# Reordering the ScalarE and VectorE queues at the seam between two feed-forward stages

### What is the reference?

```python
def _moe_ref(x, w_in, w_out):            # d_ff 2048
    h = x @ w_in
    sp = np.where(h > 20.0, h, np.log1p(np.exp(np.minimum(h, 20.0))))
    g = h * np.tanh(sp)
    return (g @ w_out).astype(np.float32)

def _moe2_ref(x, w_in, w_out, g_ln):     # 2304 tokens, 512 -> 1024 -> 512
    h = x @ w_in
    h_max = np.max(h, axis=-1, keepdims=True)
    e = np.exp(h - h_max)
    sm = e / (np.sum(e, axis=-1, keepdims=True) + 1e-09)
    solu = h * sm
    mu = np.mean(solu, axis=-1, keepdims=True)
    var = np.mean((solu - mu) ** 2, axis=-1, keepdims=True)
    ln = (solu - mu) / np.sqrt(var + 1e-06) * g_ln
    return (ln @ w_out).astype(np.float32)
```

### What does the change do?

Only the order of calls in two engines' lists is changed; no operation is added, removed or altered. On ScalarE the first `copy_p1` and `tokens_high(1)` come before all `weights_two_out`, and the table load comes behind that `copy_p1`. `square(1)` comes before `high2(0)`, and `square(2)` and `high2(1)` come before `out_copy(0)`. On VectorE the `low_out` calls are grouped in another way, with the last two before `make_c12(0)` and the two maxima, and `low2(0)` comes behind `make_c21(1)`, `variance(1)` and `make_c12(1)`.

```diff
--- before.py
+++ after.py
@@ -995,15 +995,11 @@
 
             for n in range(EARLY, NPR):
                 weights_two_in(n)
+            copy_p1(0)
             nc.scalar.preload_act_table_set("natural_log_exp_and_others")
+            tokens_high(1, 0, NPR)
             act.wait_ge(ld_g, 16)
-            for c in range(2):
-                weights_two_out(c)
-            copy_p1(0)
-            for c in range(2, 4):
-                weights_two_out(c)
-            tokens_high(1, 0, NPR)
-            for c in range(4, F2 - 2):
+            for c in range(F2 - 2):
                 weights_two_out(c)
             evict_last(KD // 2)
             evict_last(0)
@@ -1013,14 +1009,14 @@
             softmax(0)
             softmax(1)
             square(0)
+            square(1)
             high2(0)
-            square(1)
             tokens_high(2, 0, NPR)
             softmax(2)
             softmax(3)
+            square(2)
+            high2(1)
             out_copy(0)
-            high2(1)
-            square(2)
             copy_p1(2)
             square(3)
             out_copy(1)
@@ -1295,23 +1291,21 @@
 
             for n in range(EARLY, NPR):
                 low_in(n)
-            for c in range(2):
-                low_out(c)
             add_p6(0)
-            for c in range(2, 4):
+            for c in range(3):
                 low_out(c)
             make_c11(0)
             add_p7(0)
-            low_out(4)
+            for c in range(3, F2 - 2):
+                low_out(c)
             make_c22(0)
             add_p5(0)
             make_c21(0)
-            low_out(5)
+            low_out(F2 - 2)
+            low_out(F2 - 1)
             make_c12(0)
             softmax_max(0)
             softmax_max(1)
-            for c in range(F2 - 2, F2):
-                low_out(c)
             add_p6(1)
             solu(0)
             make_c11(1)
@@ -1321,10 +1315,10 @@
             add_p5(1)
             layernorm(0)
             solu(1)
+            make_c21(1)
+            variance(1)
+            make_c12(1)
             low2(0)
-            make_c21(1)
-            make_c12(1)
-            variance(1)
             layernorm(1)
             softmax_max(2)
             softmax_max(3)
```

### What did one profiled run look like?

The page is one execution under the profiler, slowest core; times in us unless marked ns, Lnnn a source line. Parts: engine busy times, 40 slices in busy tenths (PEclk is TensorE's granted clock), DMA queues, the critical chain, the costliest instruction groups (busy, mean ns, idle before and its releaser), DMA issues.

```text
span 713.5 us, 12623 instructions
## 1 busy us (share of the span) xinstructions
PE 685.6 (96%) x5098; PEld 634.0 (89%) x5098; DVE 369.0 (52%) x686; ACT 263.2 (37%) x583; POOL 184.3 (26%) x228
## 2 busy tenths in 40 slices
PE   6879879999999999999999999999989999999998
PEld 5768679999999999999999999999868888888886
DVE  7988957543233222322232223474796667666671
ACT  5868755332111211121121111135653544444441
POOL 5988920000000000000000000484535434354100
PEclk9988989999999999999999999999999999999999
DMA  8997983000000000000000030002200000000001
GB/s 232 253 204 211 253 304 119 0 1 1 1 1 0 1 1 1 1 1 0 1 1 1 1 118 1 1 1 60 60 16 16 29 31 15 16 30 29 31 16 44
DMA packets 24185, 37.51 MB, mean 53 GB/s; under 512 B 2624, under 2 KB 12864, under 8 KB 24000
## 3 DMA queue, kind: packets, MB, share of 16 engines
q1 hardware_dynamic: 24128, 36.71, 17.5%
HBM read 31.99 MB, written 4.72 MB: 51 GB/s over the span
## 4 chain that ended last, share of the span: by engine, by line
PE 83%; POOL 9%; issue 4%; DVE 3%; DMA 1%; ACT 1%; SPq 0%; POOLq 0%; DVEq 0%
PE psum L668 28%; PE psum L682 28%; PE psum L772 12%; PE psum L749 11%; POOL half_v L495 2%; PE psum L758 2%; POOL half_qk L482 2%; POOL prob L503 1%; POOL vd L496 1%; POOL qd L485 1%; POOL ylo L546 1%; DMA kT<-kT_dram 1%; DVE so L1276 1%; POOL kd L485 0%; PE psum L654 0%
## 5 line engine op out<-in xcount | busy, mean ns | idle before, releaser
L1173 DVE CAST ghi<-g_sb 128x384 fp32r<-128x384 f32 x96 | 39.7, 414 | 246.1 <-PE psum L682 189.2
L887 ACT ACTIVATE g_sb<-psum 128x384 f32<-128x384 f32 x96 | 47.2, 492 | 295.9 <-PE psum L668 292.3
L668 PE MATMUL psum<-xhi,whi 128*128 128x384 f32 x384 | 130.6, 340 | 1.7 <-issue 1.1
L668 PE MATMUL psum<-xlo,whi 128*128 128x384 f32 x384 | 130.1, 339 | 0.0
L668 PE MATMUL psum<-xhi,wlo 128*128 128x384 f32 x384 | 130.0, 338 | 0.0
L682 PE MATMUL psum<-ghi,wlo 128*128 128x384 f32 x384 | 129.0, 336 | 0.0
L682 PE MATMUL psum<-ghi,whi 128*128 128x384 f32 x384 | 129.0, 336 | 0.0
L682 PE MATMUL psum<-glo,whi 128*128 128x384 f32 x384 | 129.0, 336 | 0.0
L518 POOL TENSOR_TENSOR t<-raw 128x1024 f32<-128x1024 f32 x1 | 2.6, 2640 | 356.5 <-PE psum L682 356.5
L668 PEld LDWEIGHTS psum<-xhi,whi 128*128 128x128 f32 x384 | 73.0, 190 | 2.5 <-issue 1.7
L668 PEld LDWEIGHTS psum<-xlo,whi 128*128 128x128 f32 x384 | 73.1, 190 | 0.0
(11 more groups left out here) (121 smaller groups left out, 1065.4 us busy)
## 6 DMA issues: line engine op xcount, KB each, us to landing
wraw<-w_dram SPq DMA_DIRECT2D x12, 512.0 KB, 5.1
qT<-qT_dram SPq DMA_DIRECT2D x16, 288.0 KB, 4.5
kT<-kT_dram SPq DMA_DIRECT2D x16, 288.0 KB, 5.9
v<-v_dram SPq DMA_DIRECT2D x16, 288.0 KB
out_dram<-ob SPq DMA_DIRECT2D x18, 256.0 KB, 2.0
vw<-v_dram SPq DMA_DIRECT2D x32, 128.0 KB, 3.9
wraw<-w_dram SPq DMA_DIRECT2D x16, 256.0 KB, 5.7
raw<-w_dram SPq DMA_DIRECT2D x1, 2048.0 KB, 7.4
```

The lines of the kernel that those rows point to most:

```text
L668: ins = nc.tensor.matmul(bank, a[:, w], b[:, kdx, :], start=(kdx == 0 and n == 0), stop=(kdx == KD - 1 and n == 2))
L887: nc.scalar.activation(g_sb[:, f % HR, :], psum[:, HB1 + f % HB, 0:N1], ACT.Mish).then_inc(g_ok, 1)
L1173: nc.vector.tensor_copy(ghi[:, f % GR, :], g_sb[:, f % HR, :]).then_inc(ghi_ok, 1)
```

### What were the times without the change?

| | before |
|---|---|
| median of 3 runs | 714.29 us (714.23 to 715.35) |
| profiled execution | 715.35 us, span 713.5 us |
| TensorE matmul busy | 685.6 us, 96% |
| VectorE busy | 369.0 us, 52% |
| ScalarE busy | 263.2 us, 37% |
| GpSimd busy | 184.3 us, 26% |
| granted TensorE clock, mean | 0.985 |

### What did the forecast say?

TensorE, nearly full at the second stage's start and without holes from 543 us, passes delays on to the end. 714.3 + 3.0 = 717.3 us, the first delay inside the second; range 715.9 to 718.6.

### What happened to the run time?

Change in run time: +0.79%.

The changed kernel took 719.15 us (median of 17 runs; 713.9 to 721.86) against 713.61 us (17 runs; 708.44 to 715.35) for the kernel before in the same comparison: ratio 1.0079, 95% interval 1.0060 to 1.0097. That is 5.6 us slower. The forecast was 717.3 us in a range of 715.9 to 718.6.

A forecast was written before the change was run, and what follows sets the result against it.

The forecast's parts named there:

- The copy of transposed tile 0 waits for a square, so the output product is 2.0 us late: ScalarE, tile 0's copy out of PSUM behind tile 1's square: copy near 526.2, output product near 527.8 instead of 525.77.
- The first product of pair 2 waits for the output copy, not for GpSimd: TensorE, pair 2: its first product writes the bank that tile 0's output copy empties; the GpSimd half was long ready.
- 3.1 us late, and it contains the first delay instead of adding to it: Pair 2's first product near 536.6 instead of 533.58, behind tile 2's mean, square and copies; includes the output product's 2.0 us.
- The moves around the weight copies are worth 0 to 0.3 us either way: Start of second stage: these moves shift VectorE's low_out into other gaps, worth 0 to 0.3 us either way.
- The rival in the prediction, 713.5 us through closing the wait in front of product 3 of pair 1,: Pair 2's product waited for GpSimd; about 1.2 us closed before product 3 absorbs the first delay; within 0.2%: chance 0.09.

### Why was the prediction wrong: the direction and half of the size were right?

**The main cause.** The forecast was 3.0 us more, all from the moves of square, high2, low2 and out_copy. The change made the kernel 5.0 us longer by the traces (713.5 to 718.5 us span; timed ratio 1.0079, interval 1.0060 to 1.0097), in two parts that add up, both in the seam, the first 45 us of the second feed-forward layer (about 498 to 543 us before). With only the moves of square, high2, low2 and out_copy, the trace is 2.65 us behind at the transposes of tile 2, from which on both kernels run alike. With only the moves around the output weights (copy_p1, tokens_high and the table load ahead of weights_two_out on ScalarE, low_out grouped anew on VectorE) it is 2.40 us behind. Both kinds of move put a result that TensorE waits for behind work that it does not wait for.

**"The copy of transposed tile 0 waits for a square, so the output product is 2.0 us late": right.** Measured 2.05 us with these moves alone. ScalarE's list is strictly in order; the square needs the mean of tile 1, so the copy behind it inherits that wait.

**"The first product of pair 2 waits for the output copy, not for GpSimd": right.** The profile before named GpSimd as the one that released this product, with a wait of 1.15 us. But the copy that empties its bank had ended 0.15 us before it, and the GpSimd result that it needs was 4.7 us old. In the changed kernel the row names the output copy, with 1.71 us. With the output copy alone back in its old place, this wait was gone, and the product followed the transposes in front of it after 0.94 us instead of 2.74 us. (The end of that trace gained only 0.23 us, since its clock fell once more, just before.)

**"3.1 us late, and it contains the first delay instead of adding to it": right in form, some 0.4 us too much.** The forecast's own rows, 536.6 less 533.58, give 3.0 us and not 3.1, and 3.0 is what its sum used. With the copies' moves alone it is 2.65 us. With only high2 and low2 put back in the changed kernel the output products started 2.03 us earlier, and the product of pair 2 did not (0.37 us later, behind a wait of 4.1 us for the output copy): the first delay is inside the second. The size was off because the mean of tile 2 was taken where it stood before, behind a layernorm of tile 1 of 1.21 us; with no GpSimd operation begun just ahead of it, that layernorm took 0.81 us.

**"The moves around the weight copies are worth 0 to 0.3 us either way": wrong, and this is the step that failed.** They cost 2.40 us by themselves. The term was put in without a working of its own, as low_out calls that fill other gaps at the same durations. Product 6 of pair 0, the last block product of the first pair, waits for VectorE's add_p5(0), and that add came 2.2 us late. Three things were missing:

- ScalarE now starts on the first high half of the output weights at about 504.4 us instead of 497.3 us. VectorE idles 2.76 us until then, and has eight low_out calls left after 505 us, where it had four. With only ScalarE's order put back, and VectorE's new grouping kept, 2.02 us came back and the product that had waited was on time. What was left over the copies' moves alone, 0.33 us, is VectorE's grouping; that is the size that the forecast had given to the whole.
- The low_out calls that stand ahead of add_p5(0) now fall where GpSimd works. (Before, two calls at 502.24 us took 1.89 us beside GpSimd too, but add_p5(0) still started at 510.51 us, in time for product 6 but for 0.3 us.) Three of them took 3.17 us beside GpSimd and 2.06 us when GpSimd was held back until the add behind them, with all else as it was. That was 1.1 us of the 2.2 by which product 6 was late. By the Trainium skill, page "SBUF — State Buffer", section "SBUF: two separate sides", VectorE and GpSimd share one pair of SBUF ports as an exclusive lock, which a VectorE operation with two SBUF inputs takes against a GpSimd operation that reads SBUF. This case's traces agree as far as the delays go (they show no lock): low_out reads two SBUF operands and goes from about 0.7 to over 1 us beside GpSimd, while VectorE's adds with one operand in PSUM take 0.67 to 0.70 us with GpSimd at work or not.
- The wait of 2.3 us for product 6 was followed by a fall of TensorE's granted clock from 1.00 to 0.50, from its level of 2.4 GHz to that of 1.2 GHz. Seven matmul steps then took 0.43 us instead of 0.23 and one 0.36, 1.5 us in all. In the kernel before, a hole of 1.24 us stood a little later, in front of product 3 of pair 1; it vanished here and took up a part, so that 2.4 us were left. When GpSimd was held back, the wait for product 6 was 1.2 us, the clock stayed at 1.00 from there to the end of the seam, and the seam was 2.00 us shorter. By the Trainium skill, page "TensorE: Matmul & The Clock Gate", section "Part 1: The HAM clock gate (the "warmup" mystery)", the engine has these two clock levels and its recent activity decides between them; the steps of 0.43 and 0.23 us for the same matmul agree with the two levels.

**The rival in the prediction, 713.5 us through closing the wait in front of product 3 of pair 1,** had one true part: that wait of 1.24 us did vanish. It vanished because TensorE came late to it, not because VectorE came earlier: VectorE's add_p6(1), which product 3 waits for, started at 519.50 us instead of 517.40, after 0.97 us of waiting for TensorE.

**What stays open.** How the timed loss of 5.6 us splits beyond the traces' 5.0 us can't be said with an interval from 4.3 to 6.9 us. A fall of the clock does not come with every hole: a hole of about 2.05 us in front of the output products passed without one in four traces and was followed by one, worth 1.6 us, in the trace with only the output copy put back. So a single trace of a kernel with such holes can be off by that much, and the median time holds a mixture that was not separated. No run told the share of the clock alone from that of the late VectorE in the 2.0 us that holding GpSimd back saved. An estimate from the changed kernel's rows: product 6 is 2.16 us late, the slow steps add 1.5 us, the vanished hole takes 1.24 us off, which leaves 2.4; without the fall of the clock 0.9 us would have been left. With GpSimd held back product 6 was 1.05 us late, and only 0.35 us of it was left at the transposes of tile 2.

### What carries over to other kernels?

When a reorder moves an operation on a producer engine (here ScalarE's weight copies), follow its consumer through the whole list behind it: idle time that the consumer had used for side work is lost for good, and the side work lands in front of something that the bottleneck waits for. Take the duration of a VectorE operation from a row in which GpSimd does what it will do in the new place, above all when it reads two SBUF operands. And on a matmul-bound stretch, count a new hole as long as the 2.3 us wait seen here as a likely further loss of about 1.5 us through the clock, and read more than one trace before trusting a difference of that size.

### What did the runs show of the hardware that I had not expected?

- VectorE and GpSimd delay each other in both directions. VectorE's multiply-and-subtract with two SBUF inputs (`low_out`) went from about 0.7 to over 1 us per 128x512. GpSimd's 128x256 operation, 0.74 us when undisturbed, took 0.99 to 1.19 us beside it. A layernorm step of 128x1024 with both sides in SBUF took 0.81 us where no GpSimd operation had begun just ahead of it, and 1.21 us where one had begun 0.07 us before (528.15 and 528.22 us in the kernel before).
- In the seam the granted clock fell to 0.50 after holes of 2.4 us in four traces out of four, and in the one hole of 4.4 us, or right behind it. After holes of about 2.05 us it fell in one trace of five, and after holes of 1.2 to 1.9 us in none.
- Putting back one half of a harmful reorder made the kernel's trace 3.0 us longer than with all of it: it joined two waits into one of 4.1 us, and the clock fell behind it (13 slow steps, about 2.6 us).
